# A new order of work for the first head of a clustered attention, FFN and mixture-of-experts kernel

## The diff under test

The change reorders the work around the first head on three engines; heads 1 to 15 keep their own order. On TensorE, units 3 and 4 of head 0 come ahead of head 1's third score tile; head 2's one-hots are turned behind the second `batch`, where they stood behind the first; and four products of zeros behind the sixth score tile of head 0 give way to two ahead of head 1's one-hots. On ScalarE, the second copy of head 0's rows comes ahead of `similar(0)`, and head 2's two `cluster_rows` come behind exp 9, where they stood around exp 7. On VectorE, head 0's rows come together ahead of its clusters, and head 2's rows and clusters come behind later row maxima of head 1. The uses of PSUM bank 7 are numbered to match: head 1's maxima come ahead of head 2's one-hots.

```diff
--- before.py
+++ after.py
@@ -378,7 +378,8 @@
         for use in ("like 0", "sim 0", "turn 0", "max 0", "like 2"):
             prep[use] = len(prep)
         for n in range(HEADS):
-            for use, m in (("sim", n + 2), ("turn", n + 2), ("max", n + 1), ("like", n + 3)):
+            uses = (("sim", n + 2), ("turn", n + 2), ("max", n + 1), ("like", n + 3))
+            for use, m in uses if n else (uses[0], uses[2], uses[1], uses[3]):
                 if m < HEADS:
                     prep[f"{use} {m}"] = len(prep)
         shown = {}
@@ -944,9 +945,9 @@
                 idle_rows(4, 5)
                 for i in range(J - 1):
                     scores(0, i)
+                idle_rows(2, 7)
                 turn_onehot(1)
                 scores(0, J - 1)
-                idle_rows(4, 7)
                 turn_max(0, "max 0", J)
                 scores(1, 0)
                 for u in range(RING_T):
@@ -957,10 +958,14 @@
             def head(n):
 
                 after, later = n + 1 < HEADS, n + 2 < HEADS
+                if n == 0:
+                    turned(0, 3)
+                    turned(0, 4)
                 if after:
                     scores(n + 1, 2)
-                turned(n, 3)
-                turned(n, 4)
+                if n:
+                    turned(n, 3)
+                    turned(n, 4)
                 if later:
                     similarity(n + 2)
                 turned(n, 5)
@@ -968,7 +973,7 @@
                 if after:
                     scores(n + 1, 3)
                 batch(n, 0)
-                if later:
+                if n and later:
                     turn_onehot(n + 2)
                 if after:
                     scores(n + 1, 4)
@@ -977,6 +982,8 @@
                 if after:
                     scores(n + 1, 5)
                 batch(n, 1, (lambda: turn_max(n + 1, f"max {n + 1}", J)) if after else None)
+                if n == 0:
+                    turn_onehot(2)
                 turned(n, 10)
                 turned(n, 11)
                 if later:
@@ -1355,8 +1362,8 @@
             def first_head():
 
                 rows(0, 0)
+                rows(0, 1)
                 similar(0)
-                rows(0, 1)
                 similar(1)
                 rows(1, 0)
                 for w in range(2):
@@ -1387,12 +1394,15 @@
                 exps(n, 6)
                 if n == HEADS - 1:
                     split(0, 1, 1, True)
-                if n + 2 < HEADS:
+                if n and n + 2 < HEADS:
                     cluster_rows(n + 2, 0)
                 exps(n, 7)
-                if n + 2 < HEADS:
+                if n and n + 2 < HEADS:
                     cluster_rows(n + 2, 1)
                 exps(n, 8, 9)
+                if n == 0:
+                    cluster_rows(2, 0)
+                    cluster_rows(2, 1)
                 if n == HEADS - 2:
                     split(0, 0, 0, True)
                 if n:
@@ -1684,32 +1694,36 @@
             def first_head():
 
                 rows(0, 0)
+                rows(0, 1)
                 clusters(0)
-                rows(0, 1)
                 clusters(1)
                 for i in range(J):
                     row_max(0, i)
                 max_to_rows(0, "max 0", 0, J)
                 row_max(1, 0)
                 row_max(1, 1)
-                rows(2, 0)
-                rows(2, 1)
 
             def head(n):
 
                 after, later = n + 1 < HEADS, n + 2 < HEADS
                 if after:
                     row_max(n + 1, 2)
-                if n:
+                if n == 0:
+                    row_max(1, 3)
+                    rows(2, 0)
+                    rows(2, 1)
+                    row_max(1, 4)
+                    clusters(2)
+                else:
                     head_sum(n - 1)
-                if later:
-                    clusters(n + 2)
+                    if later:
+                        clusters(n + 2)
+                    if after:
+                        row_max(n + 1, 3)
+                    reciprocal(n - 1)
+                    if after:
+                        row_max(n + 1, 4)
                 if after:
-                    row_max(n + 1, 3)
-                if n:
-                    reciprocal(n - 1)
-                if after:
-                    row_max(n + 1, 4)
                     row_max(n + 1, 5)
                 else:
                     for part in range(2):
```

## The program it belongs to

```python
def attention(q, k, v, centroids):
    # q_n, k_n, c_n: rows over their norms
    q_assign = np.argmax(np.einsum('bhsd,hcd->bhsc', q_n, c_n), axis=-1)
    k_assign = np.argmax(np.einsum('bhsd,hcd->bhsc', k_n, c_n), axis=-1)
    mask = q_assign[:, :, :, None] == k_assign[:, :, None, :]
    scores = np.where(mask, scale * np.matmul(q, k.transpose(0, 1, 3, 2)), -1e9)
    attn = np.exp(scores - np.max(scores, axis=-1, keepdims=True))
    attn = attn / (np.sum(attn, axis=-1, keepdims=True) + 1e-09)
    return np.matmul(attn, v)

def reference(...):
    x = attention(q, k, v, centroids)                # as (1536, 512)
    h = x @ moe_w_in
    x = (h * sigmoid(1.702 * h)) @ moe_w_out
    return top2_of_8_experts(x, ...)
```

## Where the time went without the edit

| what | us |
|---|---|
| median of 3 runs | 895.66 (893.62 to 895.67) |
| the profiled execution's own time | 893.9 |
| its span | 892.2 |
| TensorE busy in the span | 870.5 (98%) |
| TensorE busy in 20 to 30 us | 7.27 |
| TensorE busy in 30 to 40 us and in 40 to 50 us | 10.00 each |
| clusters of head 2 on VectorE (five operations) | 29.31 to 31.22 |
| head 1's maxima turned on TensorE (L879) | starts at 36.06 |

### Its profile

How to read it: one execution, slowest core, us unless ns; L and a number is a source line. 1 busy time by engine, 2 the same in 40 slices (tenths; PEclk the granted TensorE clock), 3 DMA queues, 4 the chain that set the end, 5 groups by cost and what they waited for, 6 DMA issues and landing times.

```text
span 892.2 us, 13653 instructions
## 1 busy us (share of the span) xinstructions
PE 870.5 (98%) x5075; PEld 669.8 (75%) x5075; DVE 494.4 (55%) x901; ACT 418.2 (47%) x709; POOL 119.9 (13%) x133
## 2 busy tenths in 40 slices
PE   6999999999999999999999999999999999999996
PEld 2555656555547888878887888888888888888885
DVE  6677777787645443555354647644534353534363
ACT  5677777776665222443144424343424242433350
POOL 4011111111011000003200140500000000005062
PEclk9999999999999999999999999999999999999999
DMA  5143534355465232423432261745254543527473
GB/s 129 40 139 85 163 119 118 113 153 148 132 199 176 97 96 93 142 95 114 169 141 74 104 228 61 224 142 182 97 184 139 169 154 117 176 94 276 155 243 143
DMA packets 80214, 125.41 MB, mean 141 GB/s; under 512 B 9018, under 2 KB 43834, under 8 KB 80160
## 3 DMA queue, kind: packets, MB, share of 16 engines
q1 hardware_dynamic: 75232, 110.38, 38.9%
q0 software_dynamic: 4928, 14.35, 4.5%
HBM read 89.12 MB, written 29.39 MB: 133 GB/s over the span
## 4 chain that ended last, share of the span: by engine, by line
PE 95%; DVE 2%; ACT 1%; issue 1%; POOL 0%; DMA 0%; POOLq 0%; DVEq 0%; ACTq 0%; SPq 0%
PE psum L1007 11%; PE psum L1008 11%; PE psum L1009 10%; PE psum L1023 10%; PE psum L1022 10%; PE psum L1024 10%; PE psum L910 8%; PE psum L871 5%; PE psum L892 4%; PE psum L893 4%; PE psum L914 4%; PE psum L1020 2%; PE psum L1019 2%; PE psum L1206 1%; PE psum L831 1%; PE psum L856 1%
## 5 line engine op out<-in xcount | busy, mean ns | idle before, releaser
L1022 PE MATMUL psum<-down_hi,hid_hi 128*128 128x512 f32 x384 | 150.9, 393 | 0.4 <-DVE hid_lo L1937 0.4
L1023 PE MATMUL psum<-down_lo,hid_hi 128*128 128x512 f32 x384 | 149.9, 390 | 0.0
L1024 PE MATMUL psum<-down_hi,hid_lo 128*128 128x512 f32 x384 | 149.8, 390 | 0.0
L1631 DVE TENSOR_REDUCE neg_max<-psum 128x1 f32<-128x768 f32 x96 | 91.3, 955 | 52.9 <-PE psum L871 52.7
L1510 ACT ACTIVATE hid_hi<-psum 128x448 fp32r<-128x448 f32 x64 | 34.8, 543 | 173.5 <-PE psum L1009 173.5
L1672 DVE TENSOR_TENSOR up_lo<-raw,up_hi 128x1024 fp32r<-128x1024 f32 x56 | 68.5, 1224 | 59.1 <-ACT down_hi L1346 59.1
L1997 DVE SCALAR_TENSOR_TENSOR hid_lo<-psum,hid_hi 128x384 fp32r<-128x384 f32 x64 | 35.6, 556 | 112.3 <-ACT hid_hi L1510 112.2
L1300 ACT ACTIVATE probs<-psum 128x384 f32<-128x384 f32 x192 | 86.3, 487 | 20.4 <-PE psum L893 19.1
L1008 PE MATMUL psum<-sx_lo,up_hi 128*128 128x448 f32 x256 | 93.6, 366 | 0.0
L1007 PE MATMUL psum<-sx_hi,up_hi 128*128 128x448 f32 x256 | 93.6, 365 | 0.0
L1009 PE MATMUL psum<-sx_hi,up_lo 128*128 128x448 f32 x256 | 93.5, 365 | 0.0
(11 more groups left out here) (238 smaller groups left out, 1437.3 us busy)
## 6 DMA issues: line engine op xcount, KB each, us to landing
raw<-in_moe_w SPq DMA_DIRECT2D x64, 512.0 KB, 4.4
raw<-in_moe_w_in SPq DMA_DIRECT2D x24, 512.0 KB, 3.5
raw<-in_moe_w_out SPq DMA_DIRECT2D x24, 512.0 KB, 5.1
slot_x<-zeros SPq DMA_DIRECT2D x7, 1024.0 KB, 5.6
slot_rows<-slot_x SPq DMA_DIRECT2D x8, 768.0 KB, 6.5
raw_q<-in_q SPq DMA_DIRECT2D x30, 192.0 KB, 3.2
raw_k<-in_k SPq DMA_DIRECT2D x30, 192.0 KB, 3.7
slot_y<-y_sb SPq DMA_DIRECT2D x7, 768.0 KB, 3.6
```

The lines of the kernel that those rows point to most:

```text
L1022: mm(dst, hid_hi[:, held, cols], down_hi[:, slot, f % GP], start=(f == 0), stop=False)
L1023: mm(dst, hid_hi[:, held, cols], down_lo[:, slot, f % GP], start=False, stop=False)
L1024: return mm(dst, hid_lo[:, held, cols], down_hi[:, slot, f % GP], start=False, stop=(f == pieces - 1))
L1631: dv.tensor_reduce(neg_max[:, m % 2, i:i + 1], psum[:, held:held + 2, 0:HALF], AX.XY, ALU.max, negate=True)\
```

## A guess before measuring

TensorE, busy from 30 us, bounds the kernel. A 0.6 us gain is taken back by 0.5 us; head 2's first score tile slips from 37.86 to near 39.5 us: about 1.4 us slower, 897.0 us, between 894.7 and 898.8 us.

## Measured

Run time stayed within half a per cent, up by 0.21%.

The changed kernel takes 898.01 us (median of 12 runs, 896.63 to 898.38), the kernel before, measured beside it, 895.66 us (12 runs, 893.62 to 897.62). The ratio is 1.0021, with a 95% interval of 1.0012 to 1.0031: slower by 1.1 to 2.8 us. The profiled execution took 897.32 us, its span is 895.6 us. From 42 us on TensorE keeps the order of before. Head 2's third score tile is 2.85 us late (42.70 to 45.55 us). The span grew by 3.4 us: about 0.3 us more is lost between there and 543 us, and 0.3 us near 550 us, where the granted clock dipped to 0.76 (mean of 550 to 555 us) and did not before.

A forecast was written before the change was run, and what follows sets the result against it.

The forecast's parts named there:

- Only the first 40 us move, and what they lose stays: Whole kernel: TensorE is busy without a break from 30 us, so a loss or gain in the first 40 us stays.
- The two copies moved forward at the start cost nothing: Very start: the copies fill idle time of ScalarE and VectorE; head 0's first score tile doesn't wait on them.
- Two zeros ahead of the one-hots run at half clock, hold back the sixth score tile and delay head 0's maxima by 0.5 us: Around 18 us, clock 0.50: head 0's sixth score tile held back about 0.9 us, row maxima end about 0.5 us later.
- the prediction's own rival: Clock stays up around 18 us, zeros cost nothing, early last maximum hides one-hots: about 894.5 us; no chance of its own.
- Head 1's fourth score tile comes 1.3 us earlier, and its maxima 0.6 us: Tile, at 29.45 us before, starts some 1.3 us earlier; last maximum ends only about 0.6 us sooner, offset by 0.5 us.
- The one-hots wait for the maxima to leave bank 7, then two copies of 0.80 us, then the tile: After maxima near 36 us: 0.95 us operation, transposes, two copies; head 2's first score tile near 39.5 us, not 37.86 us.

## Looking back

### Why the prediction came out right, and where its steps did not

The kernel was forecast 1.4 us slower, at 897.0 us; it became 2.35 us slower in the medians (895.66 to 898.01 us; 1.1 to 2.8 us by the interval of the ratio). The outcome has two causes. The larger is head 2's one-hots, now turned behind head 1's maxima: with them alone put back, the kernel took 895.95 us instead of 898.01 us, and the chain from the turned maxima to head 2's first score tile went back from 3.73 to 1.80 us. The smaller is the four removed products of zeros, which had kept TensorE busy behind head 0's sixth score tile: with the zeros alone put back, it took 896.96 us. With both put back it took 895.12 us, not told apart from before.

- *Only the first 40 us move, and what they lose stays.* Nearly right: what was lost up to 46 us stayed, and of the 3.4 us by which the span grew, 0.6 us came later, half of it in a dip of the clock near 550 us. Head 2's first score tile started 2.78 us later than before. 0.80 us of that lies ahead of head 0's first score tile (14.75 to 15.55 us), where the first products ran at the slow clock for longer in this one execution; three other kernels with the same work at the start reached that tile at 14.89 to 14.96 us, so it is not put down to the change.
- *The two copies moved forward at the start cost nothing.* Right as far as the times can tell: with them in place and the two costly parts undone, the kernel took 895.12 us.
- *Two zeros ahead of the one-hots run at half clock, hold back the sixth score tile and delay head 0's maxima by 0.5 us.* This step failed, in its mechanism and its size. It took the clock of the trace before as given, and that clock differs between executions: in two traces with the zeros as before (the one-hots alone moved, and both parts put back) the sixth score tile took 0.61 to 0.62 us, at full clock, where the trace before has 1.01 us. With the change the clock was full at 18 us as well, the two products took 0.61 us, the tile came in time, and head 0's maxima were turned 0.40 us sooner after its first tile than before. With the two products added and the four behind the tile kept, the kernel took 895.34 us, not told apart from before. What cost was the removal: an idle time of 1.40 us, and then half clock at 23.3 us on units and `likeness`, for which everything behind waits. It lengthened the step from the turned maxima to head 1's third tile from 5.15 to 6.64 us; done alone, the same removal made it 6.66 us. So the condition of the prediction's own rival, a full clock around 18 us that makes the two zeros free, came true, and the kernel still became slower.
- *Head 1's fourth score tile comes 1.3 us earlier, and its maxima 0.6 us.* Nearly right: 1.47 us for the tile (3.19 to 1.72 us behind the third), and 1.04 us for the maxima in the same count (9.80 to 8.76 us). Part of this is that the one-hots' transposes have also left that stretch: with one-hots and zeros put back, the maxima came 0.73 us sooner. The gain is real in the traces but under what the times can tell.
- *The one-hots wait for the maxima to leave bank 7, then two copies of 0.80 us, then the tile.* Right in mechanism: the forecast had about 3.5 us from the turned maxima to the tile (36 to 39.5 us), the trace 3.73 us. The same part alone, in the kernel before, gave 3.73 us too.

The prediction's own steps add up to 1.6 us (a first score tile of head 2 at 39.5 us instead of 37.86 us), not to the 1.4 us that it states. The traces have, from head 0's first score tile to head 2's, 23.11 us before and 25.09 us after, 1.98 us more: 0.40 us less up to the turn of head 0's maxima, 1.49 us more from there, 1.04 us less up to the turn of head 1's maxima, 1.93 us more behind it. The zeros were thus worth 1.1 us against a forecast of 0.5 us, the one-hots 1.9 us against 1.7 us, and the larger gain took part of that back. That the forecast came so close is in part luck: one error was covered by another.

The Trainium skill, on the page "TensorE: Matmul & The Clock Gate", section "What's actually happening", says that the clock depends on how busy TensorE was lately, and that the gate's count does not start anew with the kernel. The traces fit this: the first eight products of zeros began at 4.96 us in both kernels and took 3.12 us before and 3.62 us after, and all five traces with the four products behind the sixth tile have no half clock at 24 to 27 us, while all three without them do.

What stays open is how the medians divide. With the one-hots alone moved in the kernel before, it took 3.2 us more, and with the zeros alone moved 2.9 us more (0.7 to 3.9 and 1.8 to 4.4 us by their intervals), where the steps in their traces lose 1.6 and 1.4 us. Each kernel was profiled once, and the clock's turns differ from run to run, also where nothing was edited: head 0's first score tile started between 14.75 and 17.26 us, and near 550 us the clock fell in five of the eight traces, which cost about 0.3 us in three and 1.7 us in two. The trace of the kernel before is of an execution of 893.9 us, 1.8 us below its median. The trace after has a mean granted clock of 0.993, as five of the 12 runs (896.63 to 897.32 us); the other seven had 0.990 or 0.991 (897.96 to 898.38 us), the median lies among them, and none was profiled. So the traces show which steps became longer, and not all of the 2.35 us.

### What to carry to other kernels

A preparation step that stands early in an engine's order may look idle and still be what feeds the next head: before moving it behind another step, follow its chain to the end (shared bank, transposes, copies, first consumer) and compare that with the time at which the consumer runs now. Products of zeros are not priced by their own time, and the clock of one trace isn't given: ask which idle time they fill, and what would run if the clock fell just behind it.

### What the runs showed of the hardware that was not expected

The stretch at half clock does not belong to a place in the program. Before it lay at 17.7 to 21.1 us, after at 23.3 to 26.7 us. In the changed kernel with the one-hots put back it lasted from 21.8 to 32 us, although TensorE was busy without a break from 23 us on.

PEclk reads 1.00 from the first slice on, also where the first products ran slowly. In the trace after, the eight zeros at 4.96 us took 3.62 us (0.45 us each) and the four at 13.62 us took 1.04 us (0.26 us each), under the same recorded clock. At the start the lengths of equal products tell the clock, not the column. In the kernel before with the one-hots alone moved, the column shows no half clock between 4 and 48 us, yet the same four products took 1.89 us, as long as the four at half clock before (1.87 us), and head 0's first score tile came 2.51 us later than before:

```profile
15.33 1.89 PE L934 MATMUL psum<-zeros,ident_b 128*128 128x512 bf16 x4
17.26 1.44 PE L872 MATMUL psum<-ka,qa 80*128 80x384 f32 x6
```
